# Moving the rank products, the next block's transposes and the casts of x by a step in the first mixture of experts

## The edit

The rank products move from behind the up projection of step 5 to in front of that of step 4; the two halves of the next block's transposes move from behind the up projections of steps 6 and 7 to in front of them. ScalarE's casts and VectorE's low parts of x follow one step earlier, in steps 5 and 6. VectorE forms the destinations in step 4 instead of 5 and the gates in step 7 instead of 4.

```diff
                 for f in range(2, FC):
                     down(i, b, f - 2)
                     beside(o, FC * j + f - 2)
-                    up(i, b, f)
-                    if f < 4 and j == BPE - 1 and o + 1 < E:
-                        turn_w2(o + 1, f)
-                    if f == 5:
+                    if f == 4:
                         if j == BPE - 1 and o + 1 < E:
                             pe.wait_ge(w2_kept, FC * DH // TPC * (o + 2))
                         ranks(i)
...
                         bring_half(i + 1, 0)
-                bring_half(i + 1, 1)
+                    elif f == 7:
+                        bring_half(i + 1, 1)
+                    up(i, b, f)
+                    if f < 4 and j == BPE - 1 and o + 1 < E:
+                        turn_w2(o + 1, f)
...
                         if f == 2:
                             exponentials(i)
-                        elif f >= FC - DH:
-                            high_half(i + 1, f - FC + DH)
+                        elif FC - 1 - DH <= f < FC - 1:
+                            high_half(i + 1, f - FC + 1 + DH)
...
                         elif f == 4:
+                            destinations(i)
+                        elif f == 7:
                             gates(i)
-                        elif f == 5:
-                            destinations(i)
-                        elif f >= FC - DH:
-                            low_half(i + 1, f - FC + DH)
+                        if FC - 1 - DH <= f < FC - 1:
+                            low_half(i + 1, f - FC + 1 + DH)
```

## The computation

```
h = f[:, t] * h + (1 - f[:, t]) * x[:, t]              # scan over 5056 steps: y, 4 x 5056 x 256
x = y.reshape(20224, 256)
# first experts: (token, expert) pairs in falling order of their logits, at most
# cap = 20224 // 8 = 2528 tokens for each expert
out[mask] = relu(x[mask] @ w1[e]) @ w2[e]              # w1[e] 256 x 1024, w2[e] 1024 x 256, 8 experts
# second experts: each token to its best expert, times the softmax gate
out[mask] = gate[mask] * (relu(x[mask] @ w1[e]) @ w2[e])
```

## The kernel as it stood

| | |
|---|---|
| median of three runs | 2335.39 us |
| the profiled execution's own time | 2344.65 us |
| its span in the trace | 2342.9 us |
| TensorE busy (share of the span) | 2218.2 us (95%) |
| VectorE, ScalarE, GpSimd busy | 59%, 35%, 42% |
| busy in 800 to 900 us: TensorE, VectorE | 98.66, 76.69 us |
| granted TensorE clock, 300 to 1300 us | 1.00 |
| page, stores of the second pass, issue to landing | 2.4 us |
| the four operations of the gates, one block | 823.79 to 824.61 us |

### Profiler output for the unedited kernel

One profiled execution on the slowest core, in us unless ns is written; L12 is line 12 of the kernel. 1 busy time (PEld: TensorE's weight loads), 2 busy tenths in 40 slices (PEclk: granted clock), 3 DMA queues, 4 the chain that ended last, 5 costly groups with the idle time before them and its releaser, 6 DMA issues. The chain is left out here.

```text
span 2342.9 us, 51858 instructions
## 1 busy us (share of the span) xinstructions
PE 2218.2 (95%) x18040; PEld 2099.0 (90%) x18041; DVE 1372.3 (59%) x3360; ACT 821.1 (35%) x2027; POOL 975.6 (42%) x1060
## 2 busy tenths in 40 slices
PE   8883799999999999999999699999999999999999
PEld 7872689888898989889898699999999999999998
DVE  8877777877868787786645533333333333333333
ACT  5540324242332424243333233333333333333333
POOL 7762224333333333333333353544444536336333
PEclk9996799999999999999999899999999999999999
DMA  8984121121212112122121131212121212111111
GB/s 301 307 290 164 55 69 46 41 73 37 78 41 76 44 37 73 43 76 75 44 75 50 43 110 45 75 41 81 40 81 44 81 45 70 54 45 44 42 45 41
DMA packets 86191, 182.95 MB, mean 78 GB/s; under 512 B 14318, under 2 KB 50929, under 8 KB 86066
## 3 DMA queue, kind: packets, MB, share of 16 engines
q0 software_dynamic: 31872, 85.58, 11.7%
q1 hardware_dynamic: 40722, 82.34, 10.3%
q10 hardware_dynamic: 13472, 13.37, 1.6%
HBM read 118.94 MB, written 64.13 MB: 78 GB/s over the span
## 5 line engine op out<-in xcount | busy, mean ns | idle before, releaser
L1933 DVE SCALAR_TENSOR_TENSOR m_hl<-m_hP,m_hh 128x256 fp32r<-128x256 f32 x664 | 282.0, 425 | 518.6 <-ACT m_hh L1893 518.4
L1893 ACT ACTIVATE m_hh<-m_hP 128x256 fp32r<-128x256 f32 x664 | 254.8, 384 | 501.5 <-PE m_hP L1846 501.2
L1170 ACT ACTIVATE m_hh<-m_hP 128x512 fp32r<-128x512 f32 (+1 forms) x320 | 189.7, 593 | 581.8 <-PE m_hP L1032 579.0
L887 POOL DMA_INDIRECT y_rows<-spare,m_dest x164 | 182.0, 1110 | 504.9 <-DVE m_dest L1519 400.3
L1479 DVE SCALAR_TENSOR_TENSOR m_hl<-m_hP,m_hh 128x512 fp32r<-128x512 f32 (+1 forms) x320 | 218.4, 683 | 261.0 <-ACT m_hh L1170 257.0
L1785 POOL DMA_INDIRECT xg<-y_rows,m_idx x168 | 165.6, 986 | 101.2 <-POOL m_idx L1781 70.3
L877 POOL DMA_INDIRECT spare<-h_rows,m_idx x164 | 184.0, 1122 | 54.8 <-issue 37.5
L1796 POOL DMA_INDIRECT out_dram<-m_rows,m_dest x166 | 166.7, 1004 | 50.6 <-issue 50.6
L1781 POOL COPY m_idx<-rows_i 128x2 int32 (+1 forms) x84 | 15.4, 184 | 389.4 <-ACT m_meta L1897 365.9
L1846 PE MATMUL m_hP<-xh,w_0h 128*128 128x256 f32 x656 | 131.7, 282 | 6.5 <-issue 6.5
L1857 PE MATMUL m_yP<-w_1h,m_hh 128*128 128x256 f32 x672 | 137.3, 286 | 0.0
(11 more groups left out here) (314 smaller groups left out, 5668.2 us busy)
## 6 DMA issues: line engine op xcount, KB each, us to landing
spare<-in_moe_w_dram SPq DMA_DIRECT2D x32, 1024.0 KB, 6.6
f_in<-in_f_logit_dram SPq DMA_DIRECT2D x39, 512.0 KB, 5.9
x_in<-in_x_dram SPq DMA_DIRECT2D x39, 512.0 KB, 5.3
h_rows<-rows ACTq DMA_DIRECT2D x25, 512.0 KB, 6.5
h_rows<-spare SPq DMA_DIRECT2D x14, 512.0 KB, 5.4
xg<-y_rows,m_idx POOLq DMA_INDIRECT x168
out_dram<-m_rows,m_dest POOLq DMA_INDIRECT x166, 2.4
spare<-h_rows,m_idx POOLq DMA_INDIRECT x164
```

Of the source, the lines that this page charges most:

```text
L887: pool.indirect_dma_start(dst[:, :], bass.IndirectOffsetOnAxis(ap=dest[:, k:k + 1].bitcast(U32), axis=0), rows[(i - 1) % 2][:, k, 0:ROW].b ...
L1170: act.activation(hh[f % 2][:, tokens(i)], hP[f % 2][:, tokens(i)], ACT.Relu).then_inc(hh_ready, 1)
L1893: act.activation(hh[f % AHEAD][:], hP[f % AHEAD], ACT.Relu).then_inc(hh_ready, 1)
L1933: dve.scalar_tensor_tensor(out=hl[f % AHEAD][:], in0=hP[f % AHEAD], scalar=0.0, in1=hh[f % AHEAD][:].bitcast(F32), op0=ALU.max, op1=ALU.su ...
```

## Measured

Run time went up by 0.72%.

With the change the kernel took 2353.28 us (median of seven runs, 2347.99 to 2364.64) against 2336.5 us for the kernel before, measured beside it: a ratio of 1.0072, 95% interval 1.0049 to 1.0094. It is slower, by 0.7%.

A forecast was written before the change was run, and what follows sets the result against it. The prediction took TensorE's own instructions, plus any new wait, to set the time: 2335.4 us less 4.4 for joined small products plus 3 for late gathers gave 2334 us, range 2325 to 2346.

The forecast's parts named there:

- only TensorE's own instructions count, and any new wait: Where the change acts, TensorE sets the time and hardly waits from 470 to 1380 us; no instruction is removed.
- one chain only, gates to scatter to gather to transposes: GpSimd's chain: scatter starts 6.4 us later, the gather lands about 825.4, TensorE wants it before the up projection at 826.31.
- VectorE's stalls on the earlier casts: In the case for slower: VectorE now also stalls on earlier casts, the gather being regularly late.
- the wait that the prediction quoted: TensorE's largest wait of an up projection, for low parts of h, 470 to 1380 us: sums to 2.5 us.
- The prediction's case for the other side: Gather regularly late, TensorE waits 0.5 us in each of 40 blocks: 2351 us; slower overall had chance 0.17.
- The moved transposes: Four transposes moved between a down and an up projection cost the same: 0.44 us, 0.11 for each unhidden load.
- The late gather: Gather in front of the transposes: margin under 1 us in some 15 plain blocks; 15 x 0.2 = 3 us allowed.
- the plain blocks that were counted: Some 15 plain blocks with margin under 1 us, where late VectorE or slow issue costs 0.2 us each.
- The gain from small products that join: Transposes joining counts, search or gate products save one bare load, 0.11 us, in 40 places of seven experts: 4.4 us.

## Review

### Why the prediction was wrong

The forecast was 2334 us, no change that matters, with a range up to 2346; the kernel took 2353.28 us, 0.72% more than before.

**The main cause.** VectorE works through its instructions in order, and the change puts two things in front of work that TensorE waits for. First, the low part of x in step 6 now waits for transposes that stand behind a down projection and for ScalarE's cast, and behind it stand the masks and member counts of the search that finds the next expert's tokens, which TensorE counts. Putting the search in front of this second low part took the stage of the first experts (first to last copy of finished rows) from 1046.5 to 1040.0 us. The waiting by itself is not the loss: VectorE stood 72.0 us waiting for casts in the changed kernel, half of it in step 6, and none in the kernel before, but with both causes put right 38.0 us of it were left and cost nothing in sum. Secondly, the four operations of the gates moved into step 7, in front of the search, and with them the scatter and the next gather moved late: back in step 4 they took the stage to 1041.8 us and the wait for the first rows of the second experts from 15.9 to 14.1 us. Both edits together gave a stage of 1035.8 us and 2336.26 us in all, just as before the change (1035.8 us, ratio 1.0001). The two parts are about equal: 6 us for the low part, 4 to 5 and another 2 at the handover for the gates.

The gates' part is not the search's alone. With the gates moved in the kernel before and nothing else, the stage lost 4.7 us, 3.8 of them in the count after the first blocks. Put back in the changed kernel they gave back 4.7 us in another way: the search gained 4.3 us at that count and lost 4.0 at the one in the second blocks, in front of whose mask the gates then stood; the net gain came from rows that were no longer late (2.2 us), low parts of h in the first blocks that were late behind the gates (1.1 us) and smaller differences.

The Trainium skill, TensorE: Matmul & The Clock Gate, section "Architectural detail: the array is 16× 32×32, not 1× 128×128", says "ACT/DVE are strict FIFO". The trace agrees: the mask that follows the low part of x needs nothing of x, yet it started 1.77 us after the low part of h where VectorE stood idle for the cast (426.10 and 424.33 us), and 1.21 us after it in the kernel before (424.86 and 423.65).

**The step that failed** is the price of the move on VectorE. The prediction took it that "only TensorE's own instructions count, and any new wait", and then looked for new waits on one chain only, gates to scatter to gather to transposes. It named VectorE's stalls on the earlier casts, but only as a reason for a late gather, not for what else stands behind them in VectorE's queue. What the search would lose was put at nothing. The wait that grew stood in the same view as the wait that the prediction quoted, one line above it and larger (kernel before, TensorE's waits, 470 to 1380 us):

```profile
PE m_bank L930 <- DVE m_above L1286: 2.7, 8, 0.3
```

That the search's slack was gone could also have been read in the kernel before: at the end of an expert's first block VectorE runs from 423.65 to 428.95 us without a gap, and TensorE starts to count at 428.80 us. With the change that mask came 1.17 us later, measured from the count's start, and 1.08 us of it were TensorE's in each of six searches (the count took 1.67 us instead of 0.59, start to start); where the members are counted another 0.5 us went.

The prediction's case for the other side, TensorE waiting 0.5 us for rows in each of 40 blocks, gave 2351 us and so came close to the time measured. That was luck: the rows were late in seven blocks, 2.3 us in all, and most of the loss lies in the search's waits for VectorE.

**What held.** The moved transposes cost nothing by themselves: 0.43 us in front of an up projection against 0.44 us in front of a down projection. In the last expert, with no search, a block changed by 0.03 or 0.04 us, but for its last block, whose rows came late. The late gather was seen rightly too, about 1 us from the edge: the transposes' weight loads waited for it seven times, 2.3 us in all, where 3 us were allowed. That the sums agree is partly luck: the waits came in the first blocks of six experts and in the last block, not in the plain blocks that were counted, and they vanished with the gates back in step 4.

**What was mis-sized.** The gain from small products that join was put at 4.4 us, 0.11 us in each of 40 places. With the gates back in step 4 and the search in front of the second low part of x, the fourth and fifth blocks, which hold many of the joins, gained 1.85 us in all, and the first and third another 0.6; what the second blocks gain can't be told apart from what their count loses. A half's transposes behind search products took 0.39 to 0.41 us to the up projection instead of 0.35 to 0.36, so that of the 0.09 us that a down projection loses behind transposes (1.55 us instead of 1.46 in the kernel before) about half was saved. The Trainium skill, same page, section "LDWEIGHTS (loading the stationary operand)", gives a load as columns / 1.2 ns, which would be an estimated 107 ns for 128 columns; the 0.43 to 0.44 us here for a half's four transposes, 0.11 us for each load, agree. So it is the join, not the load, that was taken too high.

**What was left out.** The handover to the second experts had no term. The last scatter of the first experts stands behind the one before it on GpSimd, and with the gates late both are late: 1.7 us of TensorE's wait in front of the second experts, seen in every kernel with the gates in step 7 (waits of 15.9, 16.0 and 16.2 us) and in none with them in step 4 (14.1 to 14.2 us).

**What stays open.** With both edits the second blocks still lose 2.4 us in a count that waits for a mask; the destinations and the first low part of x, which now stand in front of it, were not moved alone. And the median of the whole kernel fell by 12.5 us when the search was put in front of the second low part, twice what the stage shows; the changed kernel's seven runs are 16.7 us apart.

### What to carry to other kernels

Before an instruction moves on an engine that works in order, list what stands behind it there and who waits for that: an engine with 77% busy time can have no slack at all in the one step that the busiest engine waits for. An operation that waits for a chain of other engines belongs behind the independent work of its step, not in front of it. And where the part of the kernel that isn't touched varies by more than the effect (the first block's rows came anywhere from 280.9 to 293.9 us here), compare the stage from its first to its last event, not the spans.

### What the runs showed of the hardware that was not expected

Indirect transfers on GpSimd mostly hold the engine for 0.95 to 1.03 us, but some for up to twice that: in the first block of six experts the changed kernel's last scatter took 1.56 to 2.08 us and its second gather 1.69 to 2.01, and there the transposes waited 0.21 to 0.32 us for rows. The slow ones go with VectorE: in the first experts of the changed kernel all 52 that took over 1.5 us ran beside a VectorE instruction of more than 1.3 us for at least 0.3 us, and of the 237 that took under 1.1 us only 19 did. The other five traces show the same; no run moved VectorE's instruction to test it. The longest wait for rows, 0.8 us in the last block, had no slow issue before it. A margin of 1 us on such a chain is one slow issue wide.
